# Attention, experts and a rational layer on one core: tokens routed in groups during attention, two tiles sorted first

### What does this kernel compute?

```python
# 1. local attention: 8 heads of 64, chunks of 32 queries, 8 memory keys + 56 nearby keys
a = softmax(scale * q_c @ concat(mem_k, k_ctx).T);  x = a @ concat(mem_v, v_ctx)
# 2. one expert of 8 for each token
logits = x @ w_gate + modality_bias[modality_id]
e_idx = argmax(logits, axis=1)
gate_w = softmax(logits)[arange(N), e_idx]
for e in range(8):
    mask = e_idx == e
    out[mask] = gate_w[mask, None] * (relu(x[mask] @ w1[e]) @ w2[e])   # w1 512x1024, w2 1024x512
# 3. rational activation: w_in 512x2048, w_out 2048x512
h = out @ w_in
g = (a0 + a1*h + a2*h**2 + a3*h**3) / (1 + |b0|*|h| + |b1|*h**2 + 1e-6)
result = g @ w_out
```

### Which lines change?

Blocks are put in four groups, 0 to 8, 9 to 17, 18 to 26 and 27 to 31. For the first three, the steps of routing (logits, first maximum, ranks, slots) are done on DVE between attention's own steps, a few iterations behind; the ranks come from PE products that add up earlier blocks, and from a carry that POOL adds up; POOL also makes the one-hot rows of their slots, prepares the bias, and splits the second matrix of expert 0, which is now loaded during attention. Only the last group is routed behind attention. The numbers of tiles 0 and 1 are sorted first, and those of the others after tile 0's first product, which takes the rounded matrix before the remainder. Gates are still sorted by products, now behind tile 1's step instead of ahead of it, and their one-hot rows are made on DVE instead of POOL. The second matrix of a later expert is split one tile step later.

```diff
...
+GROUPS = ((0, 9), (9, 18), (18, 27), (27, NB))
+IN_A = len(GROUPS) - 1
+SOON = 2
+PREPARE, W2_STEPS, W2_LOADS = 5, (14, 16), (6, 8, 10, 12)
+RANK_AT = NB * E
...
             store_x(n)
+            if n in W2_LOADS:
+                w2_piece(W2_LOADS.index(n), 0, 0)
...
         sp.wait_ge(gate_done, NB)
         sp.wait_ge(win_split, 2 * DC * (WA // WPIECE))
         load_w1(0, 0, 0)
-        load_w2(0, 0, 0)
         sp.wait_ge(load_tab_done, 1)
+        sp.wait_ge(xg_in, 16)
+        sp.wait_ge(w_rounded[0], DC * F // WSPLIT)
         n_used = used_experts(sp)
...
+        G_ = nc.gpsimd
+        def prepare():
+            pool.wait_ge(consts_in, 16)
+            link(G_.tensor_copy(tok_parts[:, :, :].rearrange("p v i -> p (v i)"), const("tok_parts", QB)))
+            link(G_.tensor_copy(before_pb[:, :], const("before_p", QB)))
+            link(G_.memset(onesb[:, :], 1.0))
+            link(G_.memset(added[:, :], 0.0))
+            link(G_.tensor_copy(carry[:, 0, :], added[:, :]))
+            pool.wait_ge(small_in, 16 * 4)
+            link(G_.tensor_copy(midf[:, 1, :], mid[:, :, 0]))
+            link(G_.tensor_scalar(midf[:, 0, :], midf[:, 1, :], -1.0, 1.0, ALU.mult, ALU.add))
+            link(G_.tensor_tensor(bias2[:, 0, :, :], over_e(midf[:, 0, :]), over_i(mbias[:, 0, :]), ALU.mult))
+            link(G_.tensor_tensor(bias2[:, 1, :, :], over_e(midf[:, 1, :]), over_i(mbias[:, 1, :]), ALU.mult))
+            link(G_.tensor_tensor(bias2[:, 0, :, :], bias2[:, 0, :, :], bias2[:, 1, :, :], ALU.add))
+            pool.sem_inc(bias_done, 1)
+            pool.sem_inc(carry_done, 1)
+        def count(g):
+            lo, hi = GROUPS[g]
+            pool.wait_ge(onehot_done, g + 1)
+            link(G_.tensor_tensor(added[:, :], carry[:, g, :], onehot[:, lo, :], ALU.add))
+            for i in range(lo + 1, hi - 1):
+                link(G_.tensor_tensor(added[:, :], added[:, :], onehot[:, i, :], ALU.add))
+            G_.tensor_tensor(carry[:, g + 1, :], added[:, :], onehot[:, hi - 1, :], ALU.add).then_inc(carry_done, 1)
+            pool.wait_ge(carry_done, g + 2)
+        def spread(g):
+            pool.wait_ge(slot_done, g + 1)
+            for i in range(*GROUPS[g]):
+                last = G_.tensor_scalar(slot_hot[:, i, :], const("iota_slot", QB), pos_f[:, 1, i:i + 1], None, ALU.is_equal)
+            last.then_inc(hot_done, 1)
+        def w2_first(c):
+            for j in range(c * PIECES // 2, (c + 1) * PIECES // 2):
+                pool.wait_ge(w2_in[j], 32)
             cut = (c * WSPLIT, (c + 1) * WSPLIT)
...
+            G_.tensor_scalar(ring(ring_of, 0, W2_HI, *cut), ring(raw_of, 0, W2_LO, *cut), 1.0, 0.0, ALU.mult, ALU.add).then_inc(w_rounded[1], 1)
+            pool.wait_ge(w_rounded[1], c + 1)
+            G_.tensor_tensor(ring(ring_of, 0, W2_LO, *cut), ring(raw_of, 0, W2_LO, *cut),
+                             ring(ring_of, 0, W2_HI, *cut).bitcast(F32), ALU.subtract).then_inc(w_split[1], 1)
+        load_win(0, 0)
+        load_win(1, 1)
+        G_.memset(xg[:, :], 0.0).then_inc(xg_zero, 1)
+        win_piece(0)
+        win_piece(1)
+        for n in range(NB):
+            if n % 2 == 1 and (n + 3) // 2 < DC * per_c:
+                pool.wait_ge(pv_done, n)
+                win_piece((n + 3) // 2)
+            if n == PREPARE:
+                prepare()
+            for g in range(IN_A):
+                if n == GROUPS[g][1] + 2:
+                    count(g)
+                if n == min(GROUPS[g][1] + 6, NB - 1):
+                    spread(g)
+            if n in W2_STEPS:
+                pool.wait_ge(pv_done, n)
+                w2_first(W2_STEPS.index(n))
         for s in range(X_SLOTS):
             pool.wait_ge(x_stored[s], 16 * NB // X_SLOTS)
...
         gather(0)
-        for v in range(3):
-            last = nc.gpsimd.tensor_tensor(tile_gate[:, :, v, :], tile_hot[:, :, :], in_tiles(gate_parts[:, v, :]), ALU.mult)
-        last.then_inc(gate_hot_done, 1)
         pool.wait_ge(xT_done, 1)
         gather(1)
-        for c in range(DC * F // WSPLIT):
-            split_first(W2_HI, W2_LO, 1, c)
+        pool.wait_ge(tables_done, 2)
         pool.wait_ge(xT_done, 2)
         gather(2)
+        pool.wait_ge(load_tab_done, 1)
         tiles = filled_tiles(pool)
         run_tiles(pool, 3, 1, tiles, rows_step)
...
         def tile_step(u):
-            n, half = load_to_split(act, u)
+            n, half, before, half_before = load_to_split(act, u)
             relu(u)
             xT_hi_evac(u + 1)
+            if isinstance(u, int) and u == 2:
+                with act.If(n_used > 1):
+                    round_weights(1, 1, 1)
+            with act.If(before > 0):
+                round_weights(before, half_before, 1)
             with act.If(n > 0):
                 round_weights(n, half, 0)
-            if isinstance(u, int):
-                with act.If(n_used > 1):
-                    round_weights(1, 1, 1)
             hT_hi_evac(u)
-            with act.If(n > 0):
-                round_weights(n, half, 1)
         round_weights(0, 0, 0)
-        act.wait_ge(tables_done, 1)
-        round_weights(0, 0, 1)
         xT_hi_evac(0)
+        relu(0)
+        xT_hi_evac(1)
+        hT_hi_evac(0)
         act.wait_ge(load_tab_done, 1)
         n_used = used_experts(act)
+        tiles = filled_tiles(act)
+        act.wait_ge(sorted_done, 2)
         with act.If(n_used > 1):
-            round_weights(1, 1, 0, 0, 1)
-        relu(0, range(1))
-        with act.If(n_used > 1):
-            round_weights(1, 1, 0, 1)
-        relu(0, range(1, 2))
-        xT_hi_evac(1)
-        hT_hi_evac(0)
-        act.wait_ge(load_tab_done, 2)
+            round_weights(1, 1, 0)
         act.wait_ge(split_tab_done, 1)
-        tiles = filled_tiles(act)
         tile_step(1)
-        run_tiles(act, 2, 0, tiles, tile_step)
+        tile_step(2)
+        run_tiles(act, 3, 0, tiles, tile_step)
         act.wait_ge(y_done, tiles + 1)
...
+        def logits(g):
+            lo, hi = GROUPS[g]
+            if g == 0:
+                dve.wait_ge(bias_done, 1)
+            dve.wait_ge(gate_done, hi)
+            V.tensor_tensor(lg[:, lo:hi, :], logits_of(ps, lo, hi), bias2[:, 0, lo:hi, :], ALU.add).then_inc(logits_out, 1)
+        def ranks(g):
+            lo, hi = GROUPS[g]
+            dve.wait_ge(rank_done, g + 1)
+            V.tensor_copy(rank[:, lo + g:hi + g + 1, :],
+                          ps[0:QB, PL, RANK_AT:RANK_AT + (hi - lo + 1) * E].rearrange("p (i e) -> p i e", e=E)).then_inc(rank_out, 1)
+        def maximal(g):
+            lo, hi = GROUPS[g]
+            dve.wait_ge(logits_out, g + 1)
+            link(V.tensor_reduce(lmax[:, lo:hi], lg[:, lo:hi, :], AX.X, ALU.max))
+            link(V.tensor_tensor(first[:, lo:hi, :], lg[:, lo:hi, :], over_e(lmax[:, lo:hi], hi - lo), ALU.is_equal))
+        def first_maximal(g):
+            lo, hi = GROUPS[g]
+            link(V.tensor_tensor(first[:, lo:hi, :], first[:, lo:hi, :], over_i(const("e_minus8", QB), hi - lo), ALU.mult))
+            link(V.tensor_reduce(emin[:, lo:hi], first[:, lo:hi, :], AX.X, ALU.min))
+            V.tensor_tensor(onehot[:, lo:hi, :], over_e(emin[:, lo:hi], hi - lo), over_i(const("e_minus8", QB), hi - lo),
+                            ALU.is_equal).then_inc(onehot_done, 1)
+        def places(g):
+            lo, hi = GROUPS[g]
+            dve.wait_ge(rank_out, g + 1)
+            link(V.tensor_tensor(rank[:, lo + g:hi + g, :], rank[:, lo + g:hi + g, :], onehot[:, lo:hi, :], ALU.mult))
+            link(V.tensor_reduce(pos[:, lo:hi], rank[:, lo + g:hi + g, :], AX.X, ALU.add))
+        def slots(g):
+            lo, hi = GROUPS[g]
+            link(V.tensor_copy(pos_i[:, 0, lo:hi], pos[:, lo:hi]))
+            V.tensor_scalar(pos_i[:, 1, lo:hi], pos_i[:, 0, lo:hi], 7, None, ALU.arith_shift_right)
+            link(V.tensor_scalar(pos_i[:, 2, lo:hi], pos_i[:, 0, lo:hi], P - 1, None, ALU.bitwise_and))
+            V.tensor_copy(pos_f[:, :, lo:hi], pos_i[:, 1:3, lo:hi]).then_inc(slot_done, 1)
+            dve.wait_ge(slot_done, g + 1)
         for n in range(-2, NB):
             if is_block(n + 1):
                 maxima(n + 1, 1)
             if is_block(n):
                 normalise(n)
+            for g in range(IN_A):
+                after = n - GROUPS[g][1]
+                if after == 1:
+                    logits(g)
+                    maximal(g)
+                if after == 2:
+                    first_maximal(g)
+                if after == 4:
+                    ranks(g)
+                    places(g)
+                if after == 5 or after == 4 and n == NB - 1:
+                    slots(g)
             if is_block(n + 2):
                 maxima(n + 2, 0)
...
+        g, (lo, hi) = IN_A, GROUPS[IN_A]
+        m = hi - lo
+        last = slice(lo, hi)
+        logits(g)
+        maximal(g)
+        first_maximal(g)
```

(218 more changed lines are left out.)

156 lines of the change are left out of this document (39 added, 117 removed).

### What does the profiler show before the change?

The page is one execution under the profiler, slowest core; times in us unless marked ns, Lnnn a source line. Parts: engine busy times, 40 slices in busy tenths (PEclk is TensorE's granted clock), DMA queues, the critical chain, the costliest instruction groups (busy, mean ns, idle before and its releaser), DMA issues.

```text
span 1084.5 us, 18859 instructions
## 1 busy us (share of the span) xinstructions
PE 1030.2 (95%) x5780; PEld 861.4 (79%) x5782; DVE 735.6 (68%) x1144; ACT 590.8 (54%) x1114; POOL 175.3 (16%) x201
## 2 busy tenths in 40 slices
PE   8899972599999999999899999999999999999998
PEld 6899971488888888888677888888888888888886
DVE  5778878745252222222179998888888988888886
ACT  5778862234242222222176677666666767666764
POOL 3222205613131121212314500000000000000000
PEclk9999995699999999999999999999999999999999
DMA  7778743161511111110430002002001001000101
GB/s 233 231 224 249 239 136 145 58 240 63 195 41 46 39 48 39 47 40 21 157 116 20 1 5 73 0 0 68 10 0 58 19 0 48 10 0 0 40 1 39
DMA packets 38729, 81.30 MB, mean 75 GB/s; under 512 B 8382, under 2 KB 9118, under 8 KB 38688
## 3 DMA queue, kind: packets, MB, share of 16 engines
q1 hardware_dynamic: 33424, 64.52, 18.1%
q0 software_dynamic: 5264, 16.26, 4.5%
HBM read 62.67 MB, written 19.40 MB: 76 GB/s over the span
## 4 chain that ended last, share of the span: by engine, by line
PE 89%; DVE 6%; DMA 2%; issue 1%; SPq 1%; ACT 1%; DVEq 0%; POOL 0%; POOLq 0%; ACTq 0%
PE ps L1453 8%; PE ps L1455 8%; PE ps L1454 8%; PE ps L1439 8%; PE ps L1441 8%; PE ps L1440 8%; PE ps L1366 4%; PE ps L1368 4%; PE ps L1367 4%; PE ps L1345 4%; PE ps L1347 4%; PE ps L1346 4%; PE ps L1254 4%; PE ps L1233 3%; PE ps L1243 2%; PE ps L1355 2%
## 5 line engine op out<-in xcount | busy, mean ns | idle before, releaser
L1453 PE MATMUL ps<-wout_hi,gT_hi 128*128 128x512 f32 x384 | 151.5, 394 | 2.1 <-DVE gT_lo L1157 2.1
L1455 PE MATMUL ps<-wout_hi,gT_lo 128*128 128x512 f32 x384 | 149.7, 390 | 0.0
L1454 PE MATMUL ps<-wout_lo,gT_hi 128*128 128x512 f32 x384 | 149.5, 389 | 0.0
L807 ACT ACTIVATE den<-ps 128x512 f32<-128x512 f32 x96 | 57.4, 598 | 158.7 <-PE ps L1441 158.7
L1439 PE MATMUL ps<-x2T_hi,win_hi 128*128 (+1 forms) x336 | 130.9, 389 | 0.9 <-DVE num L1136 0.9
L1441 PE MATMUL ps<-x2T_hi,win_lo 128*128 (+1 forms) x336 | 130.8, 389 | 0.0
L1440 PE MATMUL ps<-x2T_lo,win_hi 128*128 (+1 forms) x336 | 130.7, 389 | 0.0
L1030 DVE TENSOR_TENSOR xT_lo<-ps,xT_hi 128x512 fp32r<-128x512 f32 x27 | 18.6, 690 | 121.8 <-ACT xT_hi L745 121.8
L1130 DVE TENSOR_TENSOR num<-num,ps 128x512 f32<-128x512 f32 x96 | 65.8, 685 | 44.2 <-ACT num L808 44.0
L752 ACT ACTIVATE hT_hi<-ps 128x512 fp32r<-128x512 f32 x52 | 31.0, 597 | 117.0 <-PE ps L1355 66.1
L758 ACT ACTIVATE h_sb<-ps 128x512 f32<-128x512 f32 x52 | 31.1, 597 | 107.4 <-PE ps L1347 107.4
(11 more groups left out here) (187 smaller groups left out, 2196.7 us busy)
## 6 DMA issues: line engine op xcount, KB each, us to landing
w_raw<-moe_w SPq DMA_DIRECT2D x32, 512.0 KB, 5.7
qk_in<-qk SPq DMA_DIRECT2D x32, 448.0 KB, 4.9
v_in<-v SPq DMA_DIRECT2D x32, 260.0 KB, 3.8
x_rows<-x_sb SPq DMA_DIRECT2D x32, 192.0 KB, 2.1
out<-out_sb SPq DMA_DIRECT2D x24, 256.0 KB, 2.1
x_raw<-y_rows SPq DMA_DIRECT2D x22, 256.0 KB, 2.6
wout_raw<-moe_w_out SPq DMA_DIRECT2D x4, 1024.0 KB, 7.5
win_raw<-moe_w_in POOLq DMA_DIRECT2D x16, 224.0 KB, 5.2
```

The costliest lines, as they stand in the source:

```text
L1453: mm(bank, gT_hi[:, gs, tok], wout_hi[:, f, :], start=f == 0, stop=False, skip_group_check=True)
L1454: mm(bank, gT_hi[:, gs, tok], wout_lo[:, f, :], start=False, stop=False, skip_group_check=True)
L1455: last = mm(bank, gT_lo[:, gs, tok], wout_hi[:, f, :], start=False, stop=f == FD - 1, skip_group_check=True)
```

### How long did it take before?

| | |
|---|---|
| time, median of 3 runs | 1084.26 us (1082.13 to 1088.37) |
| the profiled execution's own time | 1086.34 us |
| its span in the profile | 1084.5 us |
| PE busy | 1030.2 us (95%) |
| DVE / ACT / POOL busy | 735.6 / 590.8 / 175.3 us |
| share of PE in the chain of work that ended last | 89% |
| start of one attention block to the next on DVE (L894) | 4.20 us (104.57 to 108.77 us) |
| x_sb of the last attention block ends on DVE | at 156.1 us |

### What did the forecast say?

Routing on DVE, a gather and table work bound the front, PE the rest. About 20 us gained at the front less about 7 us in attention left 13 us: 1071 us, range 1061 to 1083 us.

### Faster or slower?

Change in run time: +0.47%.

The changed kernel takes 1092.14 us (median of 19 runs, 1086.14 to 1096.06) against 1086.32 us for the kernel before (19 runs): ratio 1.0047, interval 1.0032 to 1.0062, which is 3.5 to 6.7 us more; the medians differ by 5.8 us.

The account below looks back on a forecast made before the run.

Parts of the forecast that it names:

- that leaves about 20 us: Front, between attention and tile 1: gain expected from the shorter routing chain after part is given back to the gates' one-hot rows.
- later tiles are PE-bound and should not change: Behind the front: the third layer and the later tiles were expected to keep their time, being bound by PE.
- the 5 us for the gates: Behind tile 1: the gates' one-hot rows, now made on DVE, should hold PE some 5 us.
- Attention grows by about 7 us: Attention: growth from added DVE operations, small products on PE and longer POOL work, leaving 13 us of gain.
- 4 us for DVE: Attention: allowance for three groups adding some 14 small operations each, with DVE idle only 0.44 us per 4.2 us block.
- 2.5 us for products: Attention: three sets of eleven small products on a full PE, 2.5 us with waits.
- 1 to 3 us for POOL: Attention: POOL's longer work may hold DVE for another 1 to 3 us.
- The tri step: Routing behind attention: 4.49 us before, to shrink to a fraction, about 4 us saved, as POOL's splits move into attention.
- e_of: Routing behind attention: 9.22 us before, to shrink to a fraction, about 9 us saved, as POOL's splits move into attention.
- the slot rows: Routing behind attention: making them, 7.95 us, leaves the chain but for the last five blocks, worth about 6 us.
- The gather: Routing behind attention: expected to stay on the path at 8.06 us.
- The rival that I named: Attention: DVE's small operations stand behind POOL's work; three or four holds cost 30 us, giving 1094 us; slower had chance 0.06.

### Why was the prediction wrong?

The prediction was 1071 us (1061 to 1083) with 13 us gained: 20 us from the front, which is the routing between attention and tile 1 (the second tile, the first of the second expert), and 7 us given back in attention. Measured: 1092.14 us, 5.8 us lost.

**The main cause: the lead of the front did not last past tile 1.** The step "that leaves about 20 us" took the start of tile 1's first product, 26 us earlier, as the gain, less 5 us for the sorting of the gates behind tile 1, and the sentence "later tiles are PE-bound and should not change" closed the account there. Counted from attention's last x_sb that start came 21.1 us earlier: 216.38 - 155.41 = 61.0 us before, 202.22 - 162.35 = 39.9 us after. That this is close to 20 us is luck: PE stood 9.3 us there for the split of the second expert's first matrix, which the forecast did not have, and the 5 us for the gates did not show. The down-product of tile 1 then needs that expert's second matrix. The load of that matrix waits until the sorted gates have been read, at 218.91 us before and 219.16 us after, since the routing tables lie where it lands; and the change rounds and splits it one tile step later, behind tile 2's relu. PE stood 7.7 us before this product and ran on at a granted clock of 0.70 from 234 to 240 us. At the transposes of tile 2's h, 7.7 us of the 21.1 us were left (83.5 us behind the last x_sb before, 75.8 us after). With the gates sorted earlier alone (load 10 us sooner behind attention) the kernel took 1093.5 us; with the split put back alone 1092.1 us; with both 1083.1 us, 9.0 us under the changed kernel and 3.7 us under the kernel before by the ratio. So the shown cause is two holds in parallel, each of which is enough.

**Mis-sized: attention.** "Attention grows by about 7 us" summed 4 us for DVE, 2.5 us for products and 1 to 3 us for POOL, which makes 7.5 to 9.5 us. From block 10 to the last block the growth was 9.9 us in one profile and 13.0 us in another (88.2 us before; 98.1 and 101.3 us). With the routing steps moved behind attention the 88.2 us came back exactly, with POOL's splits still in place. With POOL's splits moved from blocks 14 and 16 to blocks 16 and 17, away from the first group's slot steps, the growth was 6.8 us and the time 1087.0 us, 5.1 us less. The sum had the costs of each engine but not that DVE's operations stand behind POOL's, that PE then pauses, and that the granted clock may fall: where it fell, blocks 16 and 17 took 11.7 us instead of 8.6 us, and the last block took 7.64 us at a clock of 0.50 instead of 4.82 us. Where the clock fell at neither place (the profile with the gates sorted earlier) the growth was 7.1 us. So the forecast of about 7 us fits the added steps, 1.8 us of which are the holds beside the splits in blocks 14 and 15; what it left out is the clock, 2.8 us at the last block and 3.2 us more at blocks 16 and 17 in some executions.

With both terms as measured the account closes within the scatter of the executions: 9.9 to 13.0 us lost and 7.7 us won make 2.2 to 5.3 us; 3.5 to 6.7 us were measured. The pause near 48 us is left out of it. Nor would the 13 us have come without the two holds: with both edits 16.0 us were won behind attention, but 13.0 us were lost in it in the same profile, and the kernel was 3.7 us faster than before.

**What was right.** The steps of routing that were to shrink did. The tri step, which makes each expert's first tile, went from 4.49 to 0.23 us, e_of, the expert of each tile, from 9.22 to 0.23 us, the slot rows from 7.95 to 0.74 us. The gather, which I left at 8.06 us, took 4.16 us. The 5 us that the gates' one-hot rows were to hold PE did not show; no wait stands before those products, which took 1.5 us. The rival that I named, DVE behind POOL in attention, was the right mechanism for a part, but with holds of 0.3 to 1.0 us rather than three or four of 9 us. That its 1094 us lies near the measured 1092.14 us is chance: most of the miss came from tile 1's down-product, which it does not have.

The Trainium skill bears on the hold of DVE behind POOL: by "SBUF — State Buffer", section "Who interferes with whom", a DVE cast or tensor_scalar in a two-port mode waits for a GpSimd instruction that was first to take the pair of ports both engines share, an operation with two SBUF inputs contends with a GpSimd instruction that reads SBUF, and a tensor_reduce contends with neither. The traces agree: beside POOL's work the slot cast took 1.12 us instead of 0.17 us and ended 0.02 us behind the POOL instruction, and negmax's reduce kept its 0.68 us.

**Left open:** why the pause near 48 us lasts longer in some executions (block 8 took 8.1 to 8.5 us in four profiles and 10.7 to 11.3 us in four), and why and how often the clock falls at a given block; neither was tried.

### What carries over to other kernels?

A lead at the front of a chain is worth what is left of it where the next late input is needed: follow the chain beyond the point that the change moves, and list what each following step waits for with its time (a transfer at 219 us does not come sooner because PE does). When an input is late for two reasons at once, removing either one can show nothing, as here (1093.5 and 1092.1 us against 1092.1 us), while both together show it (1083.1 us). And a step slipped into a full loop can cost more than its duration where PE pauses and its granted clock falls behind the pause: two blocks took 11.7 us here instead of 8.6 us.

### What did the runs show of the hardware that was not expected?

- Small DVE operations were held beside POOL instructions, by kind: a cast of 96x18 took 1.12 us instead of 0.17 us, a product of two SBUF tensors (96x72) 0.75 us instead of 0.23 us, while tensor_reduce stayed at 0.68 us. Two DVE products of 96x960 took 5.63 us instead of 2.22 us beside three POOL products of 96x1024, and those took 8.77 us there; in the kernel before, with DVE idle beside them, three such took 5.61 us.
- The granted clock did not follow the same pause alike in every execution. PE was busy for 2.89 us of the 4 us from 84 us on in two profiles of the same kernel; behind that the clock fell to 0.50 in one and stayed at 1.00 in the other. The last block, with its pause, ran at 0.50 in the changed kernel (7.64 us) and at 1.00 in a kernel with the same attention code (4.82 us).
